# Attention windows beside the first block of products: one at every third product

**Profile.** How to read it: one execution, slowest core, us unless ns; L and a number is a source line. 1 busy time by engine, 2 the same in 40 slices (tenths; PEclk the granted TensorE clock), 3 DMA queues, 4 the chain that set the end, 5 groups by cost and what they waited for, 6 DMA issues and landing times.

```text
span 1085.8 us, 18361 instructions
## 1 busy us (share of the span) xinstructions
PE 1041.5 (96%) x5760; PEld 837.4 (77%) x5760; DVE 843.7 (78%) x1285; ACT 714.0 (66%) x1357; POOL 509.0 (47%) x558
## 2 busy tenths in 40 slices
PE   6689999998999999999999999999899999999998
PEld 5567777766777787888878888866788888888886
DVE  5778878896788887767769588799588789588783
ACT  5856666493656567666677578596477596577763
POOL 4758786007776700589701755202655304655000
PEclk9899999999999999999999999999999999999999
DMA  9767786965967879476776433565433675433672
GB/s 326 240 185 226 235 262 217 284 195 166 282 213 247 266 225 277 155 251 199 238 260 206 160 98 96 184 211 161 156 114 96 215 238 167 155 98 113 194 213 102
DMA packets 191535, 215.17 MB, mean 198 GB/s; under 512 B 19152, under 2 KB 166608, under 8 KB 191440
## 3 DMA queue, kind: packets, MB, share of 16 engines
q1 hardware_dynamic: 191440, 213.99, 62.5%
HBM read 167.78 MB, written 46.14 MB: 197 GB/s over the span
## 4 chain that ended last, share of the span: by engine, by line
PE 75%; POOL 9%; DVE 7%; DMA 3%; ACT 3%; issue 2%; SPq 1%; ACTq 0%; DVEq 0%
PE ps L735 24%; PE ps L736 23%; PE ps L737 23%; POOL wr L967 5%; DVE hl L1402 2%; PE ps L694 2%; PE ps L717 1%; DVE wr L1322 1%; DMA wraw<-w_scr 1%; PE ps L706 1%; DVE xraw L927 1%; POOL prob L941 1%; DVE s L1391 1%; ACT hl L1148 1%; POOL quarter L961 1%
## 5 line engine op out<-in xcount | busy, mean ns | idle before, releaser
L967 POOL TENSOR_TENSOR wr<-wraw,wr 128x256 fp32r<-128x256 f32 x384 | 365.4, 979 | 454.6 <-ACT wr L1074 453.1
L1402 DVE TENSOR_TENSOR hl<-s,hl 128x512 fp32r<-128x512 f32 x336 | 234.0, 711 | 67.6 <-ACT hl L1148 66.8
L735 PE MATMUL ps<-xs,wr 128*128 128x512 f32 x672 | 270.5, 403 | 11.9 <-POOL wr L967 5.5
L735 PE MATMUL ps<-hl,wr 128*128 128x512 f32 x672 | 267.6, 398 | 9.3 <-DVE hl L1402 5.7
L736 PE MATMUL ps<-xs,wr 128*128 128x512 f32 x672 | 263.7, 392 | 0.0
L737 PE MATMUL ps<-xs,wr 128*128 128x512 f32 x672 | 263.6, 392 | 0.0
L736 PE MATMUL ps<-hl,wr 128*128 128x512 f32 x672 | 262.8, 391 | 0.0
L737 PE MATMUL ps<-hl,wr 128*128 128x512 f32 x672 | 262.8, 391 | 0.0
L1074 ACT CAST wr<-wraw 128x512 fp32r<-128x512 f32 (+1 forms) x356 | 206.9, 594 | 70.2 <-DMA wraw<-w_scr 49.2
L1148 ACT CAST hl<-s 128x512 fp32r<-128x512 f32 x336 | 201.2, 620 | 46.0 <-PE ps L737 44.6
L735 PEld LDWEIGHTS ps<-hl,wr 128*128 128x128 f32 x672 | 126.9, 189 | 49.4 <-issue 23.1
(11 more groups left out here) (68 smaller groups left out, 1111.0 us busy)
## 6 DMA issues: line engine op xcount, KB each, us to landing
wraw<-w_scr SPq DMA_DIRECT2D x384, 128.0 KB, 2.5
wraw<-in_w SPq DMA_DIRECT2D x288, 128.0 KB, 2.3
wr<-l_scr SPq DMA_DIRECT2D x192, 128.0 KB, 2.8
quarter<-in_w SPq DMA_DIRECT2D x36, 512.0 KB, 4.5
w_scr<-quarter SPq DMA_DIRECT2D x32, 512.0 KB, 4.2
l_scr<-wr SPq DMA_DIRECT2D x96, 128.0 KB, 2.2
wqk<-in_qk SPq DMA_DIRECT2D x32, 320.0 KB, 3.1
wv<-in_v SPq DMA_DIRECT2D x32, 192.0 KB, 3.4
```

Source lines behind the costliest of these rows:

```text
L735: pe.matmul(ps, w_hi, x_hi_, start=first, stop=False, skip_group_check=True)
L967: pool.tensor_tensor(wr[:, n % WR, LO, :], wraw[:, n % WR, LO, :], wr[:, n % WR, HI, :].bitcast(F32), ALU.subtract).then_inc(w_lo, 1)
L1402: dve.tensor_tensor(hl[:, m % HR, LO, :], src[:, :], hl[:, m % HR, HI, :].bitcast(F32), ALU.subtract).then_inc(g_lo, 1)
```

**Starting point.**

- median of 3 runs: 1089.94 us
- profiled execution, its own time: 1087.64 us
- its span on the core: 1085.8 us
- TensorE matmul busy: 1041.5 us (96%)
- VectorE busy: 843.7 us (78%)
- ScalarE busy: 714.0 us (66%)
- GpSimd busy: 509.0 us (47%)
- mean granted TensorE clock: 0.986
- chain that ended last: PE 75%, POOL 9%, DVE 7%, DMA 3%, ACT 3%, issue 2%

**Computes.**

```python
# attention: B, H, S, D = 4, 8, 768, 64; chunks of 32 queries, 16 keys left, 8 right, 8 memory keys
scores = scale * np.matmul(q_c, k_full.transpose(0, 1, 3, 2))
scores = scores - np.max(scores, axis=-1, keepdims=True)
a = np.exp(scores)
a = a / (np.sum(a, axis=-1, keepdims=True) + 1e-09)
out[:, :, c_start:c_end] = np.matmul(a, v_full)
...
# two layers: 3072 tokens, d_model 512, d_ff 2048
h = x @ w_in
g = h - np.tanh(h)
x = g @ w_out
...
h = x @ w_in
g = np.maximum(h, 0.0) + alpha * np.minimum(h, 0.0)
out = g @ w_out
```

**Patch.** Another list of starts.

In block 0 the 16 windows start at products 0, 3, 6, 9, ... 45, where they started at 0, 3, 6, 10, 13, 16, 20, 23, 26, 30, 33, 36, 40, 43, 46, 50. In block 1 the starts are 10, 13, 16, ... 55; only the last differs, which was 56. The later steps of a window keep their distance from its start. Six products after the start of a window its turning falls on the same k as the scores of the second next window.

```diff
 def window_at(b, v):
 
-    return 50 * v // (BW - 1) if b == 0 else 10 + 46 * v // (BW - 1)
+    return 3 * v if b == 0 else 10 + 3 * v
```

**Outcome.** The kernel needs nearly the same time, 0.50% more.

The changed kernel takes 1093.41 us (median of 18 runs) beside 1087.8 us for the kernel before (18 runs): a ratio of 1.0050, 95% interval 1.0038 to 1.0062. It is slower by 0.5%, some 5.6 us. The ratios of this document are taken over all runs and are not quotients of the two medians; the two differ by up to 0.1%. The profiled execution took 1093.63 us, its span is 1091.8 us.

A forecast was written before the change was run, and what follows sets the result against it. Matmuls were taken to fill nearly all the window stretch, GpSimd full but not limiting. Grouping +1 to 2 us, waits +0 to 2, handover -1 to 2: about +0.6 us, so 1090.5 us, range 1087 to 1094.

The forecast's parts named there:

- the new grouping on TensorE: Block 0 windows on TensorE: turning before scores and mixing alone cost 0.1 to 0.2 us for nine windows, 1 to 2 us.
- the handover: From block 0's windows to the projections: the last window ends five products earlier, which may give back 1 to 2 us.
- The likeliest case: Whole kernel: time within 0.2% of the kernel before, chance 0.42, against faster 0.25 and slower 0.33.
- GpSimd is full but not the limit on average: GpSimd beside six products: 10.4 us of work against about 12.3 of matmuls, so 0 to 2 us more waiting.
- The strongest way to the other side: VectorE and GpSimd free earlier at handover, and divides meeting no weight sum, save 3 us of waits: 1087 us; faster 0.25.
- the 6 us that the forecast read from the trace: Matmuls on TensorE: they already wait some 6 us for GpSimd's divides, weight loads included.

**Why the forecast of little change was too small.**

The main cause is one late division on GpSimd. Beside the products of the first block TensorE works off 16 attention windows; GpSimd divides a window's probabilities, TensorE then turns (transposes) them, mixes them with the values, and computes the scores of later windows. GpSimd also makes weight sums, four additions each, in the same queue. In the changed kernel the window that starts at product 24 has its division at product 27, behind the weight sum of product 26, just after GpSimd has stood idle for 4.97 us for ScalarE's high parts. The four additions take until 132.28 us, the division until 133.74 us, and TensorE, ready for the turning at 131.6 us, waits 2.19 us and then works at half clock (1.2 GHz) for 3.4 us. With that weight sum put behind the division and nothing else changed, the kernel took 1090.68 us, a ratio to the kernel before of 1.0016 instead of 1.0050: about 3.7 of the 5.6 us by the ratios, give or take some 2 us by their intervals. The reverse alone, the weight sum of product 26 put in front of the division of that product in the kernel before, made it take 1094.27 us, ratio 1.0043. What is left without the late division, 0 to 3.6 us by the interval, fits the new grouping on TensorE and the handover (below), but no run shows it by itself.

Step by step:

- **The forecast of 1090.5 us, range 1087 to 1094.** The measured 1093.41 us lies inside, near its upper end, and that is in part luck. The forecast counted from 1089.94 us, the median of 3 runs, and left room for 4.1 us more; 18 runs of the kernel before gave 1087.8 us, and the change is 5.6 us. The likeliest case, a change within 0.2%, did not come about; it is slower by 0.5%.
- **GpSimd is full but not the limit on average, so 0 to 2 us more waiting.** This is the term that was mis-sized: it is 3.7 us. As waits of the matmuls alone it came out at the upper end, from 1.9 to 3.8 us; what took it past was the clock behind the longest wait (next point). The forecast saw that every second division would come right behind a weight sum, and then spread this over the windows as an average load (10.4 us of GpSimd against 12.3 us of matmuls for six products). The load did not change. What counts is the one place where GpSimd comes out of a wait late and has no slack left; in the trace of before that wait of 4.87 us was there, with the division standing first behind it. Six products earlier in the changed kernel the same order, the weight sum of product 20 in front of the division of product 21, stands behind an idle time of only 2.43 us, and turning waits 0.18 us for it. The queue works in order: the Trainium skill, PSUM — Partial Sum Buffer, section "Engine vs sequencer instructions", calls GpSimd's queue strict FIFO, and the trace agrees, with the division at 132.91 us behind a sum that it doesn't need.
- **The clock was left out.** Behind the wait, turning and scores (133.79 to 136.28 us, 2.49 us) took 1.16 us longer than the same pair at full clock one window sooner (125.04 to 126.37 us, 1.33 us), and the first matmuls of the next product 0.4 us more. So in this execution a wait of 2.19 us cost about 3.8 us. The pair one window sooner:

```profile
125.04 0.60 PE L706 MATMUL ps<-ident,wprob 128*96 128x128 f32 x4
125.56 0.88 PE L694 MATMUL ps<-wqk 64*64 64x96 f32 x16
126.37 0.50 PE L735 MATMUL ps<-xs,wr 128*128 128x512 f32 x1
```

- **The new grouping on TensorE costs 0.1 to 0.2 us for each of nine windows, 1 to 2 us.** The profiles bear this out, though no run undid the grouping alone. From the first matmul behind one window's scores to that behind the next, with three products, one turning, one mixing and one scores between, it is 155.89 - 149.49 = 6.40 us after the change, and 94.56 - 88.33 = 6.23 us before it, where mixing stood joined to scores: 0.17 us, or 1.5 us for nine. With the late division gone, 1.12 us were left at product 60, so a part was taken up elsewhere: the profile before has waits of turning of 0.17 and 0.37 us (products 29 and 32) that the kernel without the late division does not have there. After the change, from scores to scores, with mixing alone in between:

```profile
149.49 0.50 PE L735 MATMUL ps<-xs,wr 128*128 128x512 f32 x1
...
150.77 0.39 PE L737 MATMUL ps<-xs,wr 128*128 128x512 f32 x1
151.09 0.69 PE L717 MATMUL ps<-wprobT,wv 96*64 96x64 f32 x16
151.70 0.50 PE L735 MATMUL ps<-xs,wr 128*128 128x512 f32 x1
152.04 0.40 PE L736 MATMUL ps<-xs,wr 128*128 128x512 f32 x1
...
155.89 0.50 PE L735 MATMUL ps<-xs,wr 128*128 128x512 f32 x1
```

  Mixing starts 0.32 us after the matmul before it where 0.23 is usual, and the second matmul behind it 0.34 us after the first: about 0.1 us on either side, now paid for mixing alone.
- **The earlier end of the windows gives back 1 to 2 us at the handover to the projections.** It did not. TensorE's wait at product 68 for ScalarE's copies grew from 2.65 to 4.36 us, and the granted clock behind it was 0.50 from 206 to 212 us, where it was 0.74 from 199.6 to 206 us before. In all six profiles of this case product 68 starts 7.5 to 7.7 us after the last weight sum ends (191.97 and 199.69 us before the change, 199.05 and 206.76 us after it), wherever the last two windows stand: by these traces the handover hangs on that sum and its way through memory, and not on the end of the windows. Counted from product 3, the sum ends 6.5 us later after the change, and product 68 starts 6.5 us later. Putting the last two windows back to products 46 and 50 took the time only to 1093.1 us, and together with the weight sum put behind the division from 1090.68 to 1090.07 us; both differences are inside the intervals. The trace with both changes shows the chain starting 2.4 us sooner and its first addition taking 2.51 instead of 0.73 us beside a busy VectorE, so that the sum ends at the same time. The wait in the profile before, the 2.65 us:

```profile
PE ps L735 <- ACT yst L1159: 2.6, 1, 2.6
```

  What this end costs in the median stays open: by the ratios the two runs with the last windows put back gained 0.8 and 1.2 us, with some 2 us of doubt either way.
- **The strongest way to the other side, divisions that meet no weight sum at the same product.** It failed at its root: at the same product the division goes first, so meeting was the good case, and standing one product behind the bad one. Nor were 3 us of waits there to be taken away: of the 6 us that the forecast read from the trace, 4.1 us are waits of weight loads, which run beside the matmuls. The matmuls themselves waited 1.9 us, and from 80 to 140 us of the profile before they were busy for 59.28 of 60 us.

**What to carry to other kernels.**

When work is given a regular rhythm on an engine that serves several streams in order, don't compare loads: go through its queue and see what lands directly in front of the item that another engine waits for, above all behind the places where the queue itself comes out of a wait late. Where two streams meet, put the one with the near deadline first; here that order alone was worth 3.7 us in one list of starts and 4.7 us in the other, by the ratios. And before moving work out of a slack, look whether the chain that ends the slack moves with it.

**What was not expected of the hardware.**

- The half-clock stretch of 3.4 us came behind a wait of 2.19 us in the profile of the changed kernel, and not behind an equal wait of 2.19 us, at the same product, in the run with the last two windows late. In the run with the sum first in the kernel before, a wait of 3.76 us came with 6.8 us at half clock, from 131.3 us, inside the wait, to 138.1 us. These are single executions: the 12 runs with the last two windows late show mean granted clocks from 0.982 to 0.992. So no single figure for the price of such a wait stands.
- One GpSimd addition of 128x256 took 0.73 us with VectorE mostly idle and 2.51 us beside a VectorE at work almost without a break. The Trainium skill, SBUF — State Buffer, section "SBUF: two separate sides", says that a GpSimd instruction that reads SBUF and a VectorE instruction with two SBUF inputs hold one pair of ports in turn, each for its whole length. The trace agrees so far as VectorE's low parts and sums in that stretch read two SBUF tiles: during the addition of 2.51 us they kept about their usual 0.68 us, and beside the next three additions (1.06 to 1.07 us each) they took up to 1.23 us. That the ports are the reason was not tried by itself.
